# When GpSimd splits the first dense operands, and the order of splits in the first tile and in the small items

**Trace summary.** The page is one execution under the profiler, slowest core; times in us unless marked ns, Lnnn a source line. Parts: engine busy times, 40 slices in busy tenths (PEclk is TensorE's granted clock), DMA queues, the critical chain, the costliest instruction groups (busy, mean ns, idle before and its releaser), DMA issues.

```text
span 1032.4 us, 26564 instructions
## 1 busy us (share of the span) xinstructions
PE 985.6 (95%) x10935; PEld 852.2 (83%) x10935; DVE 562.9 (55%) x1075; ACT 477.2 (46%) x986; POOL 339.1 (33%) x302
## 2 busy tenths in 40 slices
PE   3799999999999978999999999999999999999997
PEld 2699999999999866887887878878878799898996
DVE  3577777767667655644353343443547456456524
ACT  2566666666666524433343333333435445333423
POOL 4566655665665741011020020200201823122302
PEclk9699999999999999999999999999999999999999
DMA  7323323333330422110010010100105331553141
GB/s 151 67 63 74 69 60 77 85 85 84 73 75 17 141 79 70 62 58 4 1 62 0 0 61 0 61 0 0 61 1 183 123 122 62 184 183 127 65 154 46
DMA packets 132747, 74.61 MB, mean 72 GB/s; under 512 B 78712, under 2 KB 124160, under 8 KB 132640
## 3 DMA queue, kind: packets, MB, share of 16 engines
q1 hardware_dynamic: 130240, 68.35, 23.7%
q10 hardware_dynamic: 2400, 4.72, 1.2%
HBM read 58.70 MB, written 14.35 MB: 71 GB/s over the span
## 4 chain that ended last, share of the span: by engine, by line
PE 56%; ACT 2%; DVE 2%; issue 1%; ACTq 0%; DMA 0%; DVEq 0%; SPq 0%
PE m_out L1702 29%; PE m_hid L1702 25%; DVE m_act_r L1573 1%; ACT m_x_f L1345 1%; PE m_out L1724 1%; PE m_out L1734 0%; DVE m_g_lo L1576 0%; ACT m_g_hi L1326 0%; DVE m_early_weights L1598 0%; DVE m_early_weights L1441 0%; DMA m_sb_col<-in_moe_b_dram 0%; ACT m_act_r L1323 0%; ACT m_early_weights L1300 0%; ACT m_early_weights L1364 0%; ACTq L1347 0%
## 5 line engine op out<-in xcount | busy, mean ns | idle before, releaser
L1573 DVE SCALAR_TENSOR_TENSOR m_act_r<-m_act_r,m_sb_col 128x512 f32<-128x512 f32 x96 | 81.0, 844 | 135.1 <-ACT m_act_r L1323 134.9
L1267 POOL TENSOR_TENSOR m_early_weights<-m_raw,m_early_weights 128x384 fp32r<-128x384 f32 x56 | 61.3, 1100 | 200.8 <-ACT m_early_weights L1361 200.1
L1253 POOL TENSOR_TENSOR m_sq<-m_x_f 128x512 f32<-128x512 f32 x18 | 20.1, 1132 | 314.5 <-ACT m_x_f L1345 313.7
L1323 ACT ACTIVATE m_act_r<-m_hid 128x512 f32<-128x512 f32 x96 | 57.1, 594 | 131.8 <-PE m_hid L1702 131.8
L1326 ACT ACTIVATE m_g_hi<-m_act_r,m_sb_col 128x512 fp32r<-128x512 f32 x96 | 69.5, 724 | 104.8 <-DVE m_act_r L1573 104.8
L1576 DVE SCALAR_TENSOR_TENSOR m_g_lo<-m_act_r,m_sb_col,m_g_hi 128x512 fp32r<-128x512 f32 x96 | 72.1, 751 | 76.1 <-ACT m_g_hi L1326 76.1
L616 DVE TENSOR_TENSOR a_resid_b<-a_vb,a_solve 128x384 bf16<-128x384 f32 x144 | 78.5, 552 | 55.8 <-PE a_solve L843 31.1
L1702 PE MATMUL m_out<-m_early_weights,m_g_hi 128*128 128x384 f32 x400 | 103.8, 340 | 4.1 <-DVE m_g_lo L1603 4.1
L1702 PE MATMUL m_hid<-m_ex_hi,m_early_weights 128*128 128x512 f32 (+1 forms) x336 | 105.6, 378 | 0.0
L1702 PE MATMUL m_out<-m_g_hi,m_early_weights 128*128 128x512 f32 x288 | 97.3, 392 | 2.5 <-DVE m_g_lo L1576 2.3
L1702 PE MATMUL m_hid<-m_x_hi,m_early_weights 128*128 128x512 f32 x288 | 97.1, 398 | 2.7 <-DVEq L1421 2.7
(11 more groups left out here) (226 smaller groups left out, 2396.2 us busy)
## 6 DMA issues: line engine op xcount, KB each, us to landing
m_raw<-in_moe_w_dram SPq DMA_DIRECT2D x56, 384.0 KB, 6.8
a_b_rows<-in_beta_dram SPq DMA_DIRECT2D x48, 128.0 KB, 3.3
a_k_raw<-in_k_dram SPq DMA_DIRECT2D x24, 192.0 KB, 3.1
a_q_raw<-in_q_dram SPq DMA_DIRECT2D x48, 96.0 KB, 2.7
a_v_raw<-in_v_dram SPq DMA_DIRECT2D x24, 192.0 KB, 3.8
xT_scratch<-a_y_T SPq DMA_DIRECT2D x48, 96.0 KB, 2.2
m_x_raw<-xT_scratch SPq DMA_DIRECT2D x6, 768.0 KB, 4.3
x2T_scratch<-m_x_f ACTq DMA_DIRECT2D x6, 768.0 KB, 3.5
```

The lines of the kernel that those rows point to most:

```text
L1253: nc.gpsimd.tensor_tensor(sq[:, min(k, 1), :], x2_f[:, k, :], x2_f[:, k, :], ALU.mult).then_inc(s["x2_sq"], 1)
L1267: nc.gpsimd.tensor_tensor(w1_part(1, f), w1_raw[:, :, c], f32(w1_part(0, f)), ALU.subtract).then_inc(e["w1_lo_ready"], 1)
L1323: nc.scalar.activation(act_r[:, f % RING, :], hid[f % RING][:, :], ACT.Relu).then_inc(s["relu_ready"], 1)
L1573: nc.vector.scalar_tensor_tensor(out=rr, in0=rr, scalar=sb_col[:, 0:1], in1=rr, op0=ALU.mult, op1=ALU.mult).then_inc(s["sq_ready"], 1)
```

**Old kernel.**

| what | before |
|---|---|
| median time | 1033.67 us (3 runs, 1031.49 to 1034.43) |
| profiled execution, its own time | 1034.73 us |
| profiled execution, its span | 1032.4 us |
| TensorE matmuls busy | 985.6 us (95% of the span) |
| VectorE busy | 562.9 us (55%) |
| ScalarE busy | 477.2 us (46%) |
| GpSimd busy | 339.1 us (33%) |
| mean granted TensorE clock | 0.985 |

**Computes.**

```python
# attention, for each head, step by step
y[t] = q[t] @ state
state = state + beta[t] * outer(k_n[t], v[t] - state.T @ k_n[t])
# dense: 3072 tokens, 384 -> 2048 -> 384
h = x @ w_in
r = np.maximum(h, 0.0)
x = (s * (r * r) + b) @ w_out
# experts: 384 -> 1024 -> 384
for e in range(E):
    mask = expert_idx == e
    h = np.maximum(x[mask] @ w1[e], 0.0)
    out[mask] = gate_w[mask, None] * (h @ w2[e])
```

**Modification.** Three parts. GpSimd waits for the last chunk's two large spreads before it starts on the dense tokens and weights. In the first dense tile ScalarE and VectorE do a chunk's first-layer work (ReLU, square, high and low part) first and its weight split after that; ScalarE's wait for the scalars `s` and `b` moves from ahead of the tile to the first use of the bias; VectorE's small `numbers()` moves from chunk 1 to chunk 2. In a small item VectorE alternates: the low part of `w2` for chunk f, then the low part of the hidden values of chunk f (before: four chunks of `w2` ahead), and it reads the item's expert, gate and block afterwards instead of before.

```diff
@@ gpsimd, end of the attention
             for i in range(HG):
                 gp.wait_ge(sg["kn"][i], count("kn", last, 1))
+                gp.wait_ge(sg["large_x"][i], count("large_x", last, 1))
             gp.wait_ge(start.s["x_in"], 16)
@@ scalar, dense tile
                 for f in range(KF):
-                    if first and f % WB < 2 and 2 + 2 * (f // WB) + f % WB < 8:
-                        split_weights(2 + 2 * (f // WB) + f % WB)
                     act.wait_ge(s["up_mm"], KF * (t + 1) + f + 1)
...
                     act.wait_ge(s["down_mm"], KF * t + f + 1)
+                    if first and f == 0:
+                        act.wait_ge(s["sb_in"], 32)
                     nc.scalar.activation(g_hi[:, f % RING, :], act_r[:, f % RING, :], ACT.Identity,
                                          bias=sb_col[:, 1:2]).then_inc(s["g_hi_ready"], 1)
+                    if first and f % WB < 2 and 2 + 2 * (f // WB) + f % WB < 8:
+                        split_weights(2 + 2 * (f // WB) + f % WB)
                     if first and f == 2:
                         expert_norms()
...
-            act.wait_ge(s["sb_in"], 32)
             tile(0, first=True)
@@ vector, dense tile
                 for f in range(KF):
-                    if first and f % WB < 2 and 2 + 2 * (f // WB) + f % WB < 8:
-                        split_weights(2 + 2 * (f // WB) + f % WB)
...
                                                    ).then_inc(s["g_lo_ready"], 1)
-                    if first and f == 1:
+                    if first and f % WB < 2 and 2 + 2 * (f // WB) + f % WB < 8:
+                        split_weights(2 + 2 * (f // WB) + f % WB)
+                    if first and f == 2:
                         numbers()
@@ vector, small item
             def rest_item(k):
                 j = NT + k
+                for f in range(KE):
+                    split_w2(j, f)
+                    hidden_low(j, f, P)
                 ex = dve.value_load(rest_e[0:1, bass.ds(k + 1, 1)], min_val=0, max_val=E - 1)
...
                                       ).then_inc(e["gate_ready"], 1)
-                for f in range(KE + AHEAD):
-                    if f < KE:
-                        split_w2(j, f)
-                    if f >= AHEAD:
-                        hidden_low(j, f - AHEAD, P)
                 dve.wait_ge(e["down_mm"], KE * (j + 2) + RING)
```

**Forecast.** TensorE, busy 95% of the span, was taken as the bound, so only gaps on its path could give time: 1033.7 - 2.3 - 1.2 - 5.4 = 1024.8 us, range 1021.5 to 1029.

**Outcome.** Change in run time: -0.97%.

| | before | changed |
|---|---|---|
| median time | 1034.05 us (1031.49 to 1034.50, 4 runs) | 1023.87 us (1023.51 to 1025.47, 4 runs) |
| ratio to before | | 0.9903, 95% interval 0.9890 to 0.9916 |
| profiled execution, its own time | 1034.73 us | 1025.47 us |
| profiled execution, its span | 1032.4 us | 1023.6 us |
| TensorE matmuls busy | 985.6 us | 982.1 us |

The change takes 10.2 us off the median. The two traced spans differ by 8.8 us. VectorE is busy 3.2 us less, although it computes exactly the same things, and TensorE 3.5 us less.

A forecast was written before the change was run, and what follows sets the result against it.

The forecast's parts named there:

- the three terms: Predicted savings at three places on TensorE's path: end of attention 2.3 us, first dense tile 1.2 us, small item 5.4 us.
- End of attention: Last two large spreads, 4.98 us together, and GpSimd's work slow each other; undisturbed they end near 363.7: 2.3 us off.
- the subtract: End of attention: VectorE's subtract queued behind the spreads, for which TensorE stands 2.66 us; its own about 0.6 us stays.
- 0.4 us from the first spread: End of attention: the first of the last two large spreads, undisturbed, gives some 0.4 us back.
- GpSimd's later splits: GpSimd's chunk of splits, about 16 us, moves some 8 us later to about 380, still ahead of the dense block.
- The forecast's way to a slower kernel: Deferred GpSimd splits meet VectorE's subtracts, end near 394, dense block about 7 us late: 1036 us; slower given 0.02.
- First dense tile: ScalarE's 1.49 us weight split leaves the first ReLU's way, TensorE's first out matmul no longer waits 1.12 us: 1.2 us off.
- small waits of the next chunks: First dense tile: small waits in the following chunks, set against the gain within the 1.2 us; no separate size given.
- Small item: TensorE's wait for the first hidden_low and the slow matmuls after it go, gate reads cost 0.2 us: together 5.4 us.
- 1.5 of lowered clock: Small item: nine hidden matmuls (1.92 us instead of 1.07) and three out matmuls (1.32 instead of 0.59) speed up: 1.5 us.
- the register reads at the end: Small item: the gate reads move to the end and may cost 0.2 us.
- the waiting term: Small item: first hidden_low comes behind a single split, near 1013.5 instead of 1017.4, cutting TensorE's 4.15 us wait: 4.1 us.

**Why the prediction was right, and where its terms were off.**

Forecast 1024.8 us, measured 1023.87 us. The direction and the three places were right; the three terms were off by 1.2, 0.5 and 1.6 us, in ways that partly cancelled.

**The main cause.** Three waits of TensorE (4.15, 2.66 and 1.12 us) fell to 0.42, 0.65 and 0 us, and the slow matmuls behind the first two were gone. In the small item and in the first tile TensorE had waited for work that stood behind weight splits, and at the end of the attention for VectorE, which stood still while GpSimd's instructions ran. In the two traces this is 3.85 us in the small item, 3.5 us at the end of the attention and 1.7 us in the first dense tile, of 8.8 us in all (0.2 us came back in between). Put into the kernel before one at a time, the three parts took off about 3.8, 3.3 and 3.4 us by their ratios, 10.5 us together, and the whole change about 10.0 us (ratio 0.9903): they add up within the intervals.

**End of attention.** The forecast said that VectorE's two large spreads (4.98 us together, where the median one takes 0.68 us) are slowed by GpSimd's dense splits, and that moving those splits gives 2.3 us. It was right that the two engines hinder each other. It named the wrong GpSimd work: the low part of the tokens was done at 361.5 us, and GpSimd copied and then subtracted weights beside the spreads. And the terms that it names, 2.66 us of waiting less 0.6 us for the subtract plus 0.4 us from the first spread, add up to 2.5 us and not to 2.3.

"Slowing each other" is not what happens either. The spread stands still until the GpSimd instruction in progress ends. Timeline rows of the kernel before, VectorE's and GpSimd's:

```profile
348.42 1.11 DVE L583 TENSOR_TENSOR a_t_small_x<-a_t_small,a_small_blk_h 128x1024 f16<-128x1024 f16 x1
350.15 1.90 DVE L583 TENSOR_TENSOR a_t_small_x<-a_t_small,a_small_blk_h 128x1024 f16<-128x1024 f16 x1
...
362.33 1.13 DVE L603 TENSOR_TENSOR a_l_small<-a_t_large,a_large_blk_h 128x1024 f16<-128x1024 f16 x1
363.38 3.92 DVE L603 TENSOR_TENSOR a_l_small<-a_t_large,a_large_blk_h 128x1024 f16<-128x1024 f16 x1
```

```profile
348.15 0.83 POOL L262 TENSOR_TENSOR a_kn<-a_k_raw,a_rnorm 128x384 f32<-128x384 f32 x1
348.94 2.57 POOL L289 TENSOR_TENSOR a_l_lo<-a_l_full,a_l_hi 128x1024 f16<-128x1024 f32 x1
...
361.45 1.47 POOL L349 CAST m_early_weights<-m_raw 128x1536 fp32r<-128x1536 f32 x1
362.99 3.77 POOL L351 TENSOR_TENSOR m_early_weights<-m_raw,m_early_weights 128x1536 fp32r<-128x1536 f32 x1
```

The first small spread ends at 349.53 us, 0.55 us after a GpSimd instruction ended (348.98); the second at 352.05, 0.54 us after the next one (351.51); the first large spread at 363.46, 0.54 us after the weight copy (362.92); and the long one at 367.31 (the pair's 362.33 + 4.98), 0.55 us after the weight subtract (366.76). Four instructions of 1.11, 1.90, 1.13 and 3.93 us, all ending 0.54 to 0.55 us behind GpSimd's, are one and the same thing: a full block and then the work. In the other direction GpSimd's subtract took 3.77 us in this place and 3.45 us in the changed kernel. The Trainium skill, "SBUF — State Buffer", section "SBUF: two separate sides", says that a VectorE instruction with two SBUF inputs and a GpSimd instruction that reads SBUF contend for one port pair, held for a whole instruction; this case agrees, with the 0.55 us above. It agrees also where GpSimd's subtract was cut in four in the same place: the longest spread took 1.48 us and the kernel 1031.32 us against 1035.29 us (ratio 0.9966). With GpSimd's wait alone the kernel took 1031.35 us (ratio 0.9968), the same within the intervals, though GpSimd there ran the whole chunk of splits later. In both kernels TensorE's stop fell from 2.66 to 0.65 us.

**The term for that place was too small by 1.2 us in the traced executions: the clock's price was left out.** I counted 2.3 us; the traces differ by 3.5 us. Counted from VectorE's subtract just ahead of the spreads to the first dense matmul, three kernels in which GpSimd waited for the spreads and which had no long stop took 24.84 us each; one with the stop and a full clock behind it took 27.07 us, and three with the stop and a lowered clock took 28.2 to 28.4 us. The 2.3 us is the wait itself (2.2 us). The rest came where the granted clock was 0.54 to 0.65 behind the stop, about the lower of the two levels (1.2 GHz of 2.4), in three of the four executions of kernels that keep GpSimd's early start. Ahead of its fall TensorE had done no matmul for 2.66 us. I had counted just this price in the small item and not here. The Trainium skill, "TensorE: Matmul & The Clock Gate", section "What's actually happening", says that at a kernel's start the number of matmuls at the low level differs from run to run for the same kernel. This case agrees in kind, behind a stop in mid-kernel: the granted clock was 0.54, 0.58 and 1.00 behind the same stop, in three kernels whose code is the same up to it.

**GpSimd's later splits cost nothing, as forecast.** I put their end near 380 us; the last ends at 379.06 us (375.61 + 3.45), 7.6 us ahead of the first dense matmul (386.62). GpSimd was not stretched by VectorE's subtracts: the four weight instructions took 1.46, 3.45, 1.47 and 3.45 us. The forecast's way to a slower kernel, splits stretched from 16 to 30 us and a dense block that waits for them, did not happen. The subtracts, which read one input from PSUM, took 0.55 to 0.56 us beside GpSimd's work and without it.

**First dense tile.** I counted 1.2 us and the traces give 1.7 us; with the tile's new order alone the kernel took 1030.87 us against 1034.53 us (ratio 0.9967, interval 2.0 to 4.9 us). The mechanism was right: ScalarE's 1.49 us split stood ahead of the first ReLU, and after it VectorE's 1.76 us split ahead of the first square. With the new order and ScalarE's wait for the scalars kept ahead of the tile, the kernel took 1031.52 us (ratio 0.9979), so the order is enough. One link of the chain the forecast didn't name: that split itself waited until 393.39 us for the load of the scalars, and what the moved wait would give without the new order is not known. The size depends on the clock, which I took as given. In the old order the first out matmul came 8.9 to 9.1 us after the first hidden one at granted clocks of 0.50, 0.76 and 1.00, at the last two because ScalarE and VectorE set it, and the whole tile took 70.0 to 71.2 us. In the new order it came after 7.85 us at 0.72 and after 6.23 us at 1.00, and the tile took 68.4 and 67.7 us. So in these traces the order gives most in the executions whose dense block begins at the full clock. The forecast set small waits of the next chunks against the gain; in the changed kernel there were none: its second and third out groups start without a wait, each 4.08 us after the one before it (398.55 and 402.63 us).

**Small item.** I counted 5.4 us: 4.1 of waiting, 1.5 of lowered clock, minus 0.2 for the register reads at the end. The traces give 3.7, 1.4 (1.92 to 1.07 us and 1.32 to 0.79 us, where the forecast had 0.59 for the last) and minus 1.3: 3.8 us. With this part alone the kernel took 1030.79 us (ratio 0.9963, 3.8 us less). The step that failed is the reads at the end, which the forecast put at 0.2 us without a row for it: they cost 1.3 us. In the old place VectorE was idle for 0.95 us only, so most of the three reads must have run beside its last sums; that is inferred. At the end they take 2.12 us in which no instruction of VectorE runs, and the last sum starts 3.2 us after TensorE's last hidden matmul ended instead of 1.9 us. With the reads moved into the middle of the item the same 2.12 us fall where VectorE has slack, and item and end together took 16.98 us instead of 18.31 us. The 0.4 us by which the waiting term missed fits the same block: VectorE's first low part took 1.17 us instead of 0.54, while GpSimd ran its own splits. This is read from the timeline and was not tried by itself.

Added up, the terms as the traces have them are 3.5 + 1.7 + 3.8 = 9.0 us, less 0.2 us between them; the prediction had 2.3 + 1.2 + 5.4 = 8.9 us. The good total owes something to errors of opposite sign. The median fell by 10.2 us, more than the traced pair, whose changed execution (1025.47 us) is the slowest of its four.

**What to carry to other kernels.**

When an instruction's longest duration is a multiple of its median, look at what the other engine that reads the same memory was running meanwhile. If the long ones all end the same short time after the other engine's instruction, it is blocked by whole instructions, and two cures worked here: start the other engine after the urgent instruction, or cut its instructions small (four pieces took 3.87 us where the whole took 3.45).

Count a TensorE stop twice: once as the wait, and once as the matmuls behind it at the lower clock, which here came in three of four executions at one stop. Where ScalarE and VectorE set the pace of a stage, a faster TensorE gains nothing there: it only waited 2.48 us instead of 1.12.

Register reads are work of the engine's queue, about 0.7 us each here (a third of 2.12 us); put them where the engine has slack, and never behind the last thing that the end waits for.

**What the runs showed of the hardware that was not expected.**

- VectorE's two-input fp16 product of SBUF tensors (0.68 us alone) took 1.11, 1.13, 1.90 and 3.93 us beside GpSimd's instructions, and ended 0.54 to 0.55 us after them each time; VectorE's subtracts with one PSUM input took 0.55 to 0.56 us in either case.
- The granted clock behind one and the same stop of 2.67 us was 0.54 in one execution and 1.00 in another; over the first 6 us of the dense block, behind another stop of 2.67 us, it was 0.50, 0.72, 0.76 and 1.00 in different executions. Behind the first stop this made 1.2 to 1.4 us of difference between executions whose code is the same up to there.
- Three register reads with nothing beside them held VectorE for 2.12 to 2.13 us.
